# Key-value products and score products of a linear-attention kernel in four quarters of 32 columns

## The chip, the cores and the metric

One NeuronCore of a Trainium2 chip runs the whole program. The metric is the device time of one execution in microseconds. TensorE multiplies; VectorE (DVE), ScalarE (ACT) and GpSimd (POOL) work on what it leaves in PSUM, its accumulator memory of eight banks; SyncE (SP) issues the transfers.

## The reference

Three blocks follow one another. The change is in the first, a linear attention with a decay of its own for each step and key dimension (4 batches, 8 heads, 768 steps, head size 48):

```python
for t in range(S):
    state = alpha[:, :, t, :, None] * state + np.einsum('bhd,bhe->bhde', k[:, :, t], v[:, :, t])
    y[:, :, t] = np.einsum('bhd,bhde->bhe', q[:, :, t], state)
```

Its output x (4 x 768 x 384) goes to a block that mixes tokens: theta = x @ w_theta, z_r = x cos theta and z_i = x sin theta, y = w_tok_r z_r + w_tok_i z_i, u = x + y, x2 = u + relu(u @ w_ch). The last block is a gated one: h = relu(x2 @ w_in), half of it normalised and mixed over tokens by w_spatial, times the other half, @ w_out.

## The kernel before

**Tiling.** The attention runs in 24 chunks of 128 steps, g = 0 to 23, six to a batch (c = g mod 6). Heads are taken in four pairs, a head at partitions 0 to 47 and its partner at 64 to 111. Inside a chunk the recurrence is three products. Scores: keys times queries, 128 x 128 for each head, masked to the past by VectorE. Key-values: keys transposed times values, what the chunk adds to the state. Attend: queries times the state (L455), plus masked scores times values (L464).

**Forms.** These products are plain float32 and use parts of TensorE's array. A matmul whose weights have 32 columns and whose output stands on 32 partitions uses a column tile; one that contracts over 48 rows from partition 0 or 64 uses a row tile. L455 and L464 already go in quarters of 32 columns. L441 (key-values) goes in halves of 64 columns, one per head of the pair; L429 (scores) takes all 128 columns, in two row tiles, one per head, which write to two banks. The large products of the later blocks are split by hand into high and low parts, three fp32r matmuls each (L525 token mix, L481 angles, L557 channel mix).

**Order.** Each engine's order is written out by hand, and semaphores tie the engines. TensorE's loop over chunks: for g below 12 `turn_k(g)` (transposes of the keys, L419) and `scores(g)` stand before the token mix of that chunk; then `token_mix`, `keys_values(g)` (not for c = 5), `attend(g)`; from chunk 11 on the next chunk's `scores(g + 1)` follow here; then `channel_mix`, `transpose_x` (L472), from chunk 11 on `turn_k(g + 1)`, token mix and `angles(g)`. In chunks with c = 0 the second token mix uses z of the chunk just before.

**Who waits.** After the key-values (semaphore kv_made) VectorE adds the carried state and decays it (L1042, L1045), and ScalarE spreads it for the next chunk's L455. After the scores (scored) VectorE masks (L1029), which L464 waits for (masked). Scores need the queries scaled by POOL (L1344, q_scaled). From the angles of a chunk VectorE and ScalarE make sines and cosines and z (L1067, L814), of which POOL takes the low part (L1357, z_lo), and token mix waits for z_lo. POOL also takes the low part of u (L1364, u_lo) for channel mix. POOL, like each engine, runs in its written order.

Of the kernel before, what the change touches and what calls it, by code (L numbers as in the profile page):

```python
# [19 lines left out]
BATCH, HEADS, SEQ, HD = 4, 8, 768, 48  # L20
# [34 lines left out]
PASSES = ((0, 0), (0, 1), (1, 0))  # L55

AHEAD = 2 * CHUNKS
TOKEN_HALVES = tuple(slice(32 * i, 32 * i + 32) for i in range(4))


def ring_uses():
# [54 lines left out]
def need(engine, sem, value):  # L116
    if value > 0:
        engine.wait_ge(sem, value)


def build(nc, akq, v_in, w_theta, w_tok_rT, w_tok_iT, w_ch, w_in, w_spT, b_sp, w_out, out, x2_dram):
    ctx = ExitStack()
    with ctx:
# [41 lines left out]
        V = [r(f"v{i}", [D]) for i in range(2)]  # L165
# [17 lines left out]
        K = [t[:, SCAN:SCAN + PAIRS * P].rearrange("p (q t) -> p q t", q=PAIRS) for t in AKQ]  # L183
        Q = [t[:, SCAN + PAIRS * P:].rearrange("p (q t) -> p q t", q=PAIRS) for t in AKQ]
# [31 lines left out]
        psS = ctx.enter_context(nc.psum_tensor("psS", [P, 2, PAIRS, P], F32))  # L216
# [48 lines left out]
        def akq_of(g):  # L265

            return (g, 1) if g < 3 else ((g + 1) % 2, (g + 1) // 2)
# [7 lines left out]
        def link(g):  # L275

            return g // CHUNKS * LINKS + g % CHUNKS
# [134 lines left out]
        def _(pe):  # L412
# [9 lines left out]
            def scores(g):  # L422
                s = akq_of(g)[0]
                pe.wait_ge(q_scaled, g + 1)
                need(pe, masked, g)
                for p in range(PAIRS):
                    for h in range(2):
                        rows = slice(64 * h, 64 * h + HD)
                        mm = pe.matmul(psS[:, h, p, :], K[s][rows, p, :], Q[s][rows, p, :],  # L429
                                       start=True, stop=True)  # L430
                mm.then_inc(scored, 1)

            def keys_values(g):
                if g % CHUNKS == LINKS:
                    return
                pe.wait_ge(v_arrived[g % 2], 16 * (g // 2 + 1))
                pe.wait_ge(kT_copied, link(g) + 1)
                for p in range(PAIRS):
                    for h in range(2):
                        rows = slice(64 * h, 64 * h + 64)  # L440
                        mm = pe.matmul(psK[rows, HD * p:HD * (p + 1)], kT[:, p, rows],  # L441
                                       V[g % 2][:, HD * (2 * p + h):HD * (2 * p + h + 1)], start=True, stop=True)
                mm.then_inc(kv_made, 1)

            def attend(g):
                s, c = g % 2, g % CHUNKS
                need(pe, xT_lo, g)
                need(pe, xT_kept, g)
                if c:
                    pe.wait_ge(state_made, link(g))  # L450
                if c:
                    for p in range(PAIRS):
                        pr = slice(2 * HD * p, 2 * HD * (p + 1))
                        for rows in TOKEN_HALVES:
                            mm = pe.matmul(psO[rows, pr], Q[akq_of(g)[0]][:, p, rows], S[c % 2][:, p, :],  # L455
                                           start=(p == 0), stop=False, skip_group_check=True)
                    mm.then_inc(asked, 1)
                pe.wait_ge(v_arrived[s], 16 * (g // 2 + 1))
                pe.wait_ge(masked, g + 1)
                for p in range(PAIRS):  # L460
                    for h in range(2):
                        e = slice(HD * (2 * p + h), HD * (2 * p + h + 1))
                        for rows in TOKEN_HALVES:
                            mm = pe.matmul(psO[rows, e], probs[:, h, p, rows], V[s][:, e],  # L464
                                           start=(c == 0 and p == 0 and h == 0),
                                           stop=(p == PAIRS - 1 and h == 1), skip_group_check=True)
                mm.then_inc(attended, 1)
# [100 lines left out]
            for c in range(CHUNKS):  # L568
                if c == 0:
                    turn_k(0)  # L570
                    keep_busy(WARM[1])
                scores(c)
                if c == 0:
                    keep_busy(WARM[2])
                if c:
                    first_mix(FIRST_UNITS[c - 1], range(CT), Z_LOW)
                    turn_k(c)
                if c == 1:
                    pe.wait_ge(theta_lo, 1)
                if c:  # L580
                    angles(c - 1, 0)
                keys_values(c)
                attend(c)
                if c < CHUNKS - 1:
                    first_mix(FIRST_UNITS[c], range(CT), Z_HIGH)
                    transpose_x(c)
                else:
                    first_mix(FIRST_UNITS[c], (0,), Z_HIGH)
                    transpose_x(c)
                    first_mix(FIRST_UNITS[c], (1, 2), Z_HIGH)  # L590
                    first_mix(FIRST_UNITS[c], range(CT), Z_LOW)
            angles(CHUNKS - 1, 0)
            for b in range(BATCH - 1):
                for c in range(CHUNKS):
                    g = (b + 1) * CHUNKS + c
                    ya, yb = units(b, c)
                    n = tile_of(b, c)
                    if g < AHEAD:
                        turn_k(g)
                        scores(g)  # L600
                    if g == CHUNKS:
                        first_mix(ya, range(CT), Z_HIGH)
                    else:
                        token_mix(ya)
                    keys_values(g)
                    attend(g)
                    if AHEAD <= g + 1 < ALL:
                        scores(g + 1)
# [876 lines left out]
```

## Time and profile before

| | |
|---|---|
| median of 3 runs | 583.84 us |
| the runs | 583.84, 799.13, 583.73 us |
| the profiled execution | 583.59 us |
| its span, first to last instruction | 581.9 us |
| TensorE (PE) busy | 567.8 us, 98% |
| VectorE busy | 395.5 us, 68% |
| ScalarE busy | 247.3 us, 42% |
| GpSimd busy | 225.9 us, 39% |
| matmul records | 5665 |

The profiled execution is 1.7 us longer than its span; the rest lies before the first and after the last instruction. A busy time is a union of spans, and matmuls overlap, so a block's busy time is not the sum of its matmuls. In a row of TensorE, `128*32 128x48` is a weight tile of 128 rows by 32 columns and a streamed tile of 128 rows by 48 columns. `x64` counts records; a float32 matmul of the attention's products has two.

### The profile page before, as it was taken

How to read it: one execution, taken by the hardware profiler on the slowest of the kernel's cores; microseconds unless marked ns; L12 is line 12 of the kernel's file. 1: busy time of each engine (PE TensorE's matmuls, PEld its weight loads, DVE VectorE, ACT ScalarE, POOL GpSimd, SP SyncE). 2: the span in 40 equal slices, each digit the busy share in tenths (PEclk: the TensorE clock that was granted, in tenths of full speed). 3: DMA queues.
4: the chain of work that ended last, by engine and by line, in shares of the span. 5: the costliest groups of instructions: out<-in, count | busy, mean ns of one | idle time of the engine just before them, and what ended most of it. 6: DMA issues, size and time to landing. Idle time of an engine off the chain costs nothing.

```text
span 581.9 us, 13427 instructions
## 1 busy us (share of the span) xinstructions
PE 567.8 (98%) x5665; PEld 540.4 (93%) x5665; DVE 395.5 (68%) x627; ACT 247.3 (42%) x462; POOL 225.9 (39%) x184
## 2 busy tenths in 40 slices
PE   6899999999999999999999999999999999999997
PEld 5688899999999999999999989998999899989997
DVE  7988997787766766766644279977537752776253
ACT  2767565453544544544453135822432243134210
POOL 2465343342422522422513047363813471347131
PEclk9999999999999999999999999999999999999999
DMA  8953222322322332323033180200220022002002
GB/s 310 319 190 114 93 70 69 111 70 70 109 70 69 115 115 88 111 70 109 3 109 123 40 285 2 82 1 0 83 83 0 1 82 81 1 1 83 1 0 82
DMA packets 21228, 49.67 MB, mean 85 GB/s; under 512 B 1712, under 2 KB 16816, under 8 KB 20656
## 3 DMA queue, kind: packets, MB, share of 16 engines
q1 hardware_dynamic: 21168, 48.81, 24.3%
q8 instruction: 45, 0.74, 0.5%
q14 instruction: 15, 0.12, 0.1%
HBM read 39.37 MB, written 9.44 MB: 84 GB/s over the span
## 4 chain that ended last, share of the span: by engine, by line
PE 83%; DVE 9%; ACT 4%; issue 2%; POOL 2%; DMA 1%; SPq 0%; DVEq 0%; ACTq 0%
PE psY L525 20%; PE psC L557 6%; PE psC L481 5%; PE psY L700 4%; PE psY L651 4%; PE psY L661 3%; PE psS L429 3%; PE psF L641 3%; PE psS L700 3%; PE psF L700 3%; PE psY L641 2%; PE psS L651 2%; PE psS L661 2%; PE psF L661 2%; PE psF L455 2%
## 5 line engine op out<-in xcount | busy, mean ns | idle before, releaser
L1357 POOL TENSOR_TENSOR z_lo<-cos_sin,z_hi 128x768 fp32r<-128x768 f32 x23 | 43.9, 1907 | 88.6 <-ACT z_hi L814 88.6
L1431 POOL TENSOR_TENSOR gated_lo<-raw_gated,gated_hi 128x384 fp32r<-128x384 f32 x32 | 35.9, 1128 | 70.3 <-ACT gated_hi L956 69.2
L1344 POOL TENSOR_TENSOR akq<-akq 128x512 f32<-128x512 f32 x23 | 27.4, 1192 | 69.9 <-DVE akq L1023 69.9
L1364 POOL TENSOR_TENSOR u_lo<-u_f,u_hi 128x384 fp32r<-128x384 f32 x24 | 28.3, 1207 | 47.0 <-ACT u_hi L819 47.0
L525 PE MATMUL psY<-tok_r_hi,z_hi 128*128 128x384 f32 x123 | 43.2, 351 | 0.1
L525 PE MATMUL psY<-tok_i_hi,z_lo 128*128 128x384 f32 x123 | 41.2, 335 | 0.0
L525 PE MATMUL psY<-tok_i_lo,z_hi 128*128 128x384 f32 x123 | 41.2, 335 | 0.0
L525 PE MATMUL psY<-tok_i_hi,z_hi 128*128 128x384 f32 x123 | 41.2, 335 | 0.0
L525 PE MATMUL psY<-tok_r_hi,z_lo 128*128 128x384 f32 x123 | 41.1, 335 | 0.0
L525 PE MATMUL psY<-tok_r_lo,z_hi 128*128 128x384 f32 x123 | 41.1, 334 | 0.0
L956 ACT ACTIVATE gated_hi<-raw_gated 128x384 fp32r<-128x384 f32 x32 | 16.4, 526 | 57.9 <-DVE raw_gated L1266 57.3
L1425 POOL TENSOR_TENSOR vn_lo<-raw_vn,vn_hi 128x512 fp32r<-128x512 f32 x24 | 33.7, 1423 | 17.0 <-ACT vn_hi L934 17.0
L1004 DVE TENSOR_TENSOR_SCAN after<-akq,restart 128x516 f32<-128x516 f32 x24 | 30.7, 1280 | 6.9 <-DMA akq<-akq 6.7
L1023 DVE TENSOR_TENSOR_SCAN akq<-akq,rtotal 128x516 f32<-128x516 f32 x24 | 33.2, 1384 | 0.8
L1029 DVE TENSOR_TENSOR scores<-psS,mask 128x1024 f32<-128x1024 f32 x24 | 29.2, 1219 | 6.4 <-PE psS L429 6.4
L1067 DVE TENSOR_TENSOR cos_sin<-x,cos_sin 128x768 f32<-128x768 f32 x23 | 23.4, 1020 | 12.7 <-ACT cos_sin L803 12.6
L1056 DVE SCALAR_TENSOR_TENSOR psC<-turns,psC 128x384 f32<-128x384 f32 x24 | 13.3, 554 | 25.4 <-ACT turns L794 25.3
L429 PE MATMUL psS<-akq 48*128 48x128 f32 x384 | 27.9, 285 | 1.1 <-DVE akq L1099 0.6
L1418 POOL TENSOR_TENSOR moments<-moments,minus_half 128x1 f32<-128x1 f32 x24 | 17.9, 747 | 28.2 <-DVE moments L1193 27.8
L1085 DVE SCALAR_TENSOR_TENSOR u_f<-psC,u_f 128x384 f32<-128x384 f32 x22 | 12.1, 552 | 24.3 <-PE psC L557 24.3
L800 ACT ACTIVATE cos_sin<-turns 128x384 f32<-128x384 f32 x24 | 12.6, 524 | 37.3 <-DVE turns L1062 37.1
L934 ACT ACTIVATE vn_hi<-raw_vn 128x512 fp32r<-128x512 f32 x24 | 14.2, 626 | 31.6 <-DVE raw_vn L1214 24.0
(307 smaller groups left out, 1829.3 us busy)
## 6 DMA issues: line engine op xcount, KB each, us to landing
akq<-akq SPq DMA_DIRECT2D x22, 770.0 KB, 4.6
v<-v_in SPq DMA_DIRECT2D x24, 192.0 KB, 5.0
x_dram<-u_f SPq DMA_DIRECT2D x8, 576.0 KB, 3.7
out<-ot SPq DMA_DIRECT2D x24, 192.0 KB, 1.9
raw_x<-x_dram SPq DMA_DIRECT2D x3, 1152.0 KB, 5.1
raw_tok_r<-w_tok_rT SPq DMA_DIRECT2D x6, 384.0 KB, 7.0
raw_tok_i<-w_tok_iT SPq DMA_DIRECT2D x6, 384.0 KB, 8.1
raw_sp<-w_spT SPq DMA_DIRECT2D x4, 576.0 KB, 6.2
```

The costliest lines, as they stand in the source:

```text
L429: mm = pe.matmul(psS[:, h, p, :], K[s][rows, p, :], Q[s][rows, p, :], start=True, stop=True)
L525: mm = pe.matmul(psY[:, j, 0:HALF], Z[s][l][:, q, tile(j)], W[m][:, s, half(h)], start=(s == 0 and q == 0 and n == 0), stop=(s == CHUNKS - ...
L557: mm = pe.matmul(bank[:, 0:HALF], WC[l][:, j, tile(m_out)], U[m][:, j, :], start=(j == 0 and k == 0), stop=(j == CT - 1 and k == 2))
L651: mm = pe.matmul(banks[n % RING][:, 0:D], GA[l][:, j, tile(i)], WO[m][:, j, :], start=(j == 0 and k == 0), stop=(j == GT - 1 and k == 2))
L661: mm = pe.matmul(banks[n % RING][:, 0:HALF], WN[l][:, j, tile(j_out)], X2[m][:, j, half(h)], start=(j == 0 and k == 0), stop=(j == CT - 1 ...
L700: mm = pe.matmul(banks[n % RING][:, 0:HALF], factor(k, l, c, i), WS[part][:, k, c], start=(not GROWS[k] and c == 0 and m == 0), stop=(c == ...
L1004: dve.tensor_tensor_scan(after[:, ::-1], ALPHA[s][:, ::-1], restart[:, ::-1], 1.0, ALU.mult, ALU.add).then_inc(after_made, 1)
L1023: dve.tensor_tensor_scan(ALPHA[s], ALPHA[s], rtotal[:, 1:], rtotal[:, 0:1], ALU.mult, ALU.add).then_inc(decayed, 1)
L1029: dve.tensor_tensor(probs[:].rearrange("p h q t -> p (h q) t"), psS[:].rearrange("p h q t -> p (h q) t"), mask[:].unsqueeze(1).to_broadcas ...
L1357: pool.tensor_tensor(Z[c][1][:], trigs[g % 2][:], f(Z[c][0][:]), ALU.subtract).then_inc(z_lo, 1)
L1425: pool.tensor_tensor(lo, raw, f(hi), ALU.subtract).then_inc(vn_lo, 1)
L1431: pool.tensor_tensor(GA[1][:, j, half(h)], ug[:, j, half(h)], f(GA[0][:, j, half(h)]), ALU.subtract).then_inc(g_lo, 1)
```

## The change

The scores of a head, one matmul with 128 weight columns (128 key steps), become four with 32 columns each; each quarter is written to 32 partitions of the same bank, and inside a quarter the two heads of the pair follow one another. The key-values of a pair, two matmuls of 64 columns, become four of 32. What is computed, the semaphores, the places in PSUM and the other engines' instructions stay. The constant is renamed. One line more moves L429 to L430; L441, L455 and L464 keep their numbers.

```diff
--- before.py
+++ after.py
@@ -55,7 +55,7 @@
 PASSES = ((0, 0), (0, 1), (1, 0))
 
 AHEAD = 2 * CHUNKS
-TOKEN_HALVES = tuple(slice(32 * i, 32 * i + 32) for i in range(4))
+QUARTERS = tuple(slice(32 * i, 32 * i + 32) for i in range(4))
 
 
 def ring_uses():
@@ -424,10 +424,11 @@
                 pe.wait_ge(q_scaled, g + 1)
                 need(pe, masked, g)
                 for p in range(PAIRS):
-                    for h in range(2):
-                        rows = slice(64 * h, 64 * h + HD)
-                        mm = pe.matmul(psS[:, h, p, :], K[s][rows, p, :], Q[s][rows, p, :],
-                                       start=True, stop=True)
+                    for to in QUARTERS:
+                        for h in range(2):
+                            rows = slice(64 * h, 64 * h + HD)
+                            mm = pe.matmul(psS[to, h, p, :], K[s][rows, p, to], Q[s][rows, p, :],
+                                           start=True, stop=True)
                 mm.then_inc(scored, 1)
 
             def keys_values(g):
@@ -436,10 +437,9 @@
                 pe.wait_ge(v_arrived[g % 2], 16 * (g // 2 + 1))
                 pe.wait_ge(kT_copied, link(g) + 1)
                 for p in range(PAIRS):
-                    for h in range(2):
-                        rows = slice(64 * h, 64 * h + 64)
+                    for q, rows in enumerate(QUARTERS):
                         mm = pe.matmul(psK[rows, HD * p:HD * (p + 1)], kT[:, p, rows],
-                                       V[g % 2][:, HD * (2 * p + h):HD * (2 * p + h + 1)], start=True, stop=True)
+                                       V[g % 2][:, HD * (2 * p + q // 2):HD * (2 * p + q // 2 + 1)], start=True, stop=True)
                 mm.then_inc(kv_made, 1)
 
             def attend(g):
@@ -451,7 +451,7 @@
                 if c:
                     for p in range(PAIRS):
                         pr = slice(2 * HD * p, 2 * HD * (p + 1))
-                        for rows in TOKEN_HALVES:
+                        for rows in QUARTERS:
                             mm = pe.matmul(psO[rows, pr], Q[akq_of(g)[0]][:, p, rows], S[c % 2][:, p, :],
                                            start=(p == 0), stop=False, skip_group_check=True)
                     mm.then_inc(asked, 1)
@@ -460,7 +460,7 @@
                 for p in range(PAIRS):
                     for h in range(2):
                         e = slice(HD * (2 * p + h), HD * (2 * p + h + 1))
-                        for rows in TOKEN_HALVES:
+                        for rows in QUARTERS:
                             mm = pe.matmul(psO[rows, e], probs[:, h, p, rows], V[s][:, e],
                                            start=(c == 0 and p == 0 and h == 0),
                                            stop=(p == PAIRS - 1 and h == 1), skip_group_check=True)
```

TensorE at chunk 13, from the end of the token mix to the channel mix, first as it was. `akq` holds decays, keys and queries, `psF` the banks psK and psO, `psS` the scores' two banks; counts here are matmuls.

```order
L525 MATMUL psY<-tok_i_hi,z_lo 128x384
L441 MATMUL psF<-v_89,kT 64x48 [waits kT_copied,v_in0]
L441 MATMUL psF<-v_89,kT 64x48 x7
L455 MATMUL psF<-state_93,akq_87 32x96 [waits state_made,xT_kept,xT_lo]
L455 MATMUL psF<-state_93,akq_87 32x96 x15
L464 MATMUL psF<-v_89,scores 32x48 [waits masked,v_in0]
L464 MATMUL psF<-v_89,scores 32x48 x31
L429 MATMUL psS<-akq_86 128x128 [waits masked,q_scaled]
L429 MATMUL psS<-akq_86 128x128 x7
L557 MATMUL psC<-u_hi,ch_hi 128x384 [waits angled,x2_made,u_lo]
```

And as it is in the changed kernel:

```order
L525 MATMUL psY<-tok_i_hi,z_lo 128x384
L441 MATMUL psF<-v_89,kT 32x48 [waits kT_copied,v_in0]
L441 MATMUL psF<-v_89,kT 32x48 x15
L455 MATMUL psF<-state_93,akq_87 32x96 [waits state_made,xT_kept,xT_lo]
L455 MATMUL psF<-state_93,akq_87 32x96 x15
L464 MATMUL psF<-v_89,scores 32x48 [waits masked,v_in0]
L464 MATMUL psF<-v_89,scores 32x48 x31
L430 MATMUL psS<-akq_86 32x128 [waits masked,q_scaled]
L430 MATMUL psS<-akq_86 32x128 x31
L557 MATMUL psC<-u_hi,ch_hi 128x384 [waits angled,x2_made,u_lo]
```

Nothing changes its place; the run of short matmuls between the token mix and the channel mix grows from 64 to 96, and L441 now has the output shape of L455 and L464 behind it.

The same engine in chunk 12, the first of a batch, where L455 is left out since the state starts at nothing, and where the second token mix, which follows the channel mix, waits for z_lo of chunk 11:

```order
 L525 MATMUL psY<-tok_i_lo,z_hi 128x384
 L525 MATMUL psY<-tok_i_hi,z_lo 128x384
-L441 MATMUL psF<-v_89,kT 64x48 [waits kT_copied,v_in0]
-L441 MATMUL psF<-v_89,kT 64x48 x7
+L441 MATMUL psF<-v_89,kT 32x48 [waits kT_copied,v_in0]
+L441 MATMUL psF<-v_89,kT 32x48 x15
 L464 MATMUL psF<-v_89,scores 32x48 [waits v_in0,masked,xT_kept,xT_lo]
 L464 MATMUL psF<-v_89,scores 32x48 x31
-L429 MATMUL psS<-akq_86 128x128 [waits masked,q_scaled]
-L429 MATMUL psS<-akq_86 128x128 x7
+L430 MATMUL psS<-akq_86 32x128 [waits masked,q_scaled]
+L430 MATMUL psS<-akq_86 32x128 x31
 L557 MATMUL psC<-u_hi,ch_hi 128x384 [waits angled,x2_made,u_lo]
 L557 MATMUL psC<-u_lo,ch_hi 128x384
```

Both edited blocks stand between the angles of chunk 11, from which z_lo comes, and that token mix; the waits stay at the first matmul of each block.

## Rows read from the trace of the kernel before

**Rows 1.** The page: span and busy shares
```profile
span 581.9 us, 13427 instructions
...
PE 567.8 (98%) x5665; PEld 540.4 (93%) x5665; DVE 395.5 (68%) x627; ACT 247.3 (42%) x462; POOL 225.9 (39%) x184
```

**Rows 2.** The page, chain that ended last, by engine and by line
```profile
PE 83%; DVE 9%; ACT 4%; issue 2%; POOL 2%; DMA 1%; SPq 0%; DVEq 0%; ACTq 0%
PE psY L525 20%; PE psC L557 6%; PE psC L481 5%; PE psY L700 4%; PE psY L651 4%; PE psY L661 3%; PE psS L429 3%; PE psF L641 3%; PE psS L700 3%; PE psF L700 3%; PE psY L641 2%; PE psS L651 2%; PE psS L661 2%; PE psF L661 2%; PE psF L455 2%
```

**Rows 3.** Windows by stage: us, busy us, clock, DMA share
```profile
10.00:60.00 50.00, 44.56 (x858) 39.27 (x857) 45.02 (x64) 35.44 (x69) 25.87 (x16) 1.00 0.65 223
...
130.00:300.00 170.00, 169.77 (x2319) 162.27 (x2318) 117.03 (x168) 78.96 (x159) 54.52 (x37) 1.00 0.25 86
```

**Rows 4.** Chain in time, 10 to 60 us by line, one piece later
```profile
by line: issue 13.3%; DVE scores L1029 11.5%; DVE after L1004 11.4%; DVE akq L1023 10.4%; DVE cos_sin L1067 6.3%; DVE akq L1012 5.4%; ACT cos_sin L803 5.3%; DVE xT_lo L1050 5.3%; ACT cos_sin L800 5.2%; DVE psC L1059 4.6%; DVE turns L1062 4.
...
75.31 0.75 PE psS L429 x9
```

**Rows 5.** What TensorE waited for: us, times, longest
```profile
PE psC L481 <- DVE xT_lo L1050: 2.4, 3, 1.1
```

**Rows 6.** L441 and L429 from 75 us: ns, first and last start
```profile
L441 PE MATMUL psF<-v,kT x224: 222/222/258, 79.7 to 281.2; 128*64 128x48 f32 x112
...
L429 PE MATMUL psS<-akq x272: 272/272/373, 75.2 to 283.8; 48*128 48x128 f32 x136
```

**Rows 7.** TensorE in windows of 30 to 90 ns, chunk 13
```profile
160.94 0.29 PE L455 MATMUL psF<-state,akq 128*32 128x96 f32 x4
...
160.94 0.37 PE L455 MATMUL psF<-state,akq 128*32 128x96 f32 x8
...
160.34 0.26 PE L441 MATMUL psF<-v,kT 128*64 128x48 f32 x2
...
162.42 0.38 PE L429 MATMUL psS<-akq 48*128 48x128 f32 x2
```

**Rows 8.** Order of time, chunk 13: start us, busy us, count
```profile
160.34 0.67 PE L441 MATMUL psF<-v,kT 128*64 128x48 f32 x16
160.94 0.87 PE L455 MATMUL psF<-state,akq 128*32 128x96 f32 x32
161.62 0.86 PE L464 MATMUL psF<-v,scores 128*32 128x48 f32 x64
162.42 1.16 PE L429 MATMUL psS<-akq 48*128 48x128 f32 x16
163.51 0.44 PE L557 MATMUL psC<-u_hi,ch_hi 128*128 128x384 f32 x1
```

**Rows 9.** These lines in chunk 13: ns min/median/max
```profile
L441 PE MATMUL psF<-v,kT x16: 222/222/257, 160.3 to 160.8; 128*64 128x48 f32 x16
...
L455 PE MATMUL psF<-state,akq x32: 246/246/270, 160.9 to 161.6; 128*32 128x96 f32 x32
...
L464 PE MATMUL psF<-v,scores x64: 206/206/206, 161.6 to 162.3; 128*32 128x48 f32 x64
...
L429 PE MATMUL psS<-akq x16: 272/272/373, 162.4 to 163.3; 48*128 48x128 f32 x16
```

**Rows 10.** Order of time, chunk 12, wait for z_lo
```profile
150.44 1.84 POOL L1357 TENSOR_TENSOR z_lo<-cos_sin,z_hi 128x768 fp32r<-128x768 f32 x1 [5.81 <-ACT z_hi L814]
...
151.68 0.60 PE L419 MATMUL psF<-ident,akq 128*128 128x128 f32 x4
...
152.33 0.44 PE L525 MATMUL psY<-tok_r_hi,z_hi 128*128 128x384 f32 x1
```

**Rows 11.** Order of time, chunk 22, wait for scaled queries
```profile
277.38 4.33 POOL L1364 TENSOR_TENSOR u_lo<-u_f,u_hi 128x384 fp32r<-128x384 f32 x3 [4.81 <-ACT u_hi L819]
...
281.67 1.19 POOL L1344 TENSOR_TENSOR akq<-akq 128x512 f32<-128x512 f32 x1
...
282.91 1.16 PE L429 MATMUL psS<-akq 48*128 48x128 f32 x16
```

## The prediction

> **What bounds the kernel now.** I read the page first: TensorE is busy 98% of the span [rows 1]. The chain of waits says the same: 83% of the way to the end is TensorE, with the two edited lines small in it, L429 at 3% [rows 2]. But an average hides stages, so I next read the windows by stage and the chain of the stretch from 10 to 60 us. From 130 us on TensorE is busy nearly all the time; between 10 and 60 us it has idle time and VectorE is as full; the granted clock is 1.00 (its 2.4 GHz level) in both stretches, so the clock is no term of this sum [rows 3]. And the chain in order of time there is VectorE and ScalarE work line after line; the edited lines come into it first with the scores of chunk 7, at 75.3 us [rows 4]. What TensorE waits for, apart from the constants at the very start most of all VectorE's xT_lo, is a few us, nearly all in the start-up [rows 5].
>
> So a microsecond saved on TensorE counts after 75 us and not before. The edited work ends at 284 us. From 75 us there are 112 key-value matmuls, 14 blocks of 8, and 136 score matmuls, 17 blocks of 8 [rows 6]. All float32 matmuls here show as two records each (8 instructions, 16 records).
>
> **How fast short matmuls go.** The narrow windows on chunk 13 show records starting in rounds: at L455 four start within the window's 35 ns (four column tiles), and in one 0.1 us later there are eight; at L441 and at L429 it is two [rows 7]. A block's busy time [rows 8] less the duration of its last record [rows 9] is the stretch between its first and last start:
> - L455 (32 columns of weights, 96 streamed, 8 rounds): 0.87 - 0.246 = 0.624 us, less 0.02 us for steps inside a round and 0.02 us for the first load, over 7: 0.083 us a round.
> - L464 (32, 48 streamed, 16 rounds): 0.86 - 0.206 = 0.654, less 0.02, over 15: 0.042 us.
> - L441 (64, 48 streamed, 8 rounds): 0.67 - 0.222 = 0.448, less 0.04 for the first load (its longest record is 257 ns, the others 222), over 7: 0.058 us.
> - L429 (128, 128 streamed, 8 rounds of two row halves): 1.16 - 0.272 = 0.888, less 0.10 for the first load, over 7: 0.112 us.
>
> From L455 and L464, a round costs 0.85 ns per streamed column plus little; with 64 weight columns it is the load that decides (0.058 us against 0.042 us for the same 48 columns).
>
> Second, going from one shape of tile to another costs a drain. From the last start of L441 to the first of L455 is 0.15 us, where L455 to L464 (same shape, 128x32) takes only 0.06 us [rows 8, 9].
>
> **The change, part by part.**
>
> Key-values. 8 matmuls of 64 columns become 16 of 32, 32 records in the same 8 rounds, now of four. That is L464's shape, so a round falls from 0.058 to 0.042 us: 8 x 0.016 = 0.13 us. The block now has the shape of L455 and L464 behind it, so the drain and L455's first load go as well. Before: L441 starts 160.34, L464 starts 161.62, 1.28 us for both blocks. After: 0.02 for the first load + 8 x 0.042 + 8 x 0.083 = 1.02 us. Gain 0.26 us a block, of which 0.13 is the rounds and 0.13 the seam. If writing another bank (psK, then psO) breaks the seam, only 0.13 is left; that is the low bound.
>
> Scores. 8 matmuls of 128 columns become 32 of 32, 64 records. If all eight tiles (two row halves by four quarters) run together, that is again 8 rounds; a round streams the same 128 columns, 128 x 0.85 = 0.109 us against 0.112. Nearly no gain in the rounds. The first load is a quarter as long (0.02 us for 0.10). Against that the last round now takes 8 starts instead of 2, at some 7 ns each (four came within 35 ns) 0.04 us more before the drain. Sum: 0.08 + 8 x 0.003 - 0.04 = 0.06 us a block; I take 0.05. No row shows row halves and column quarters at once; the nearest are L429 (halves together) and L455 (quarters together), and I take eight because both dimensions run in parallel by themselves. From above the cost is bounded by four at a time, 16 rounds: 16 x 0.109 - 8 x 0.112 = +0.85, less 0.06 for the load and step terms: +0.79 us a block.
>
> What passes on to the end. Blocks before 75 us: nothing, VectorE's chain covers them; that cover is not thin (ten of its operations between two chunks). Chunk 12 (and 18 like it): L525 waits for z_lo, which POOL ends at 152.28 and the matmul starts at 152.33, while the last transpose ahead of it started at 152.0 (151.68 + 0.60 - 0.27) and would have let it go 0.2 us later, as L429's last lets L557 go [rows 8, 10]. That chain comes from the angles of the chunk before, so whatever TensorE saves in the key-values and scores of these two chunks becomes waiting. Chunk 22: POOL ends the queries at 282.86, the scores start 282.91, and POOL was held up by three u_lo operations that hang on TensorE's work before this chunk's key-values [rows 11]; the saving of this block of key-values is lost too. The other transfers, VectorE, ScalarE and POOL streams are unchanged, and SP's queue too.
>
> Sum: key-values 14 - 3 = 11 blocks x 0.26 = 2.9 us; scores 17 - 2 = 15 blocks x 0.05 = 0.8 us. Together 3.7 us. The profiled execution took 583.59 us (span 581.9, 1.7 outside it), 0.25 under the median shown, 583.84: 583.6 - 3.7 = 579.9, against the median 580.1. I forecast 580.0 us, 0.7% less. The bounds of the small terms (seam kept or broken, score round 0.107 to 0.112) make 579.0 to 581.8.
>
> A rule that speaks against the change: many more matmuls are issued, and L464's 64 records start within 0.654 us, 10.4 ns apart [rows 8]. The Trainium skill says otherwise ("TensorE: Matmul & The Clock Gate", the section on why the gap is not 53.3 ns): starts never come closer than about 25 ns however small the matmul; "TensorEngine Tiling (Array Packing)", Instruction Overhead, likewise warns against taking a tiling factor where the moving side is already small. The trace disagrees with it for tiles in different columns. By that floor the 32 records of a key-value block would take 0.80 us where they now take 0.45 for sixteen.
>
> The same TensorE page (Part 3, packing) says that row and column tiles compose, sixteen together at 10.6 times one; no run here shows it yet, and no number above uses it.
>
> **Rivals.**
> 1. Row halves and quarters don't combine: four tiles at a time, 16 rounds a score block. +0.79 x 17 = +13.4, less 2.9 and less 2 x 0.26 for chunks 12 and 18, where TensorE is then late itself: +10, 593.7 us. For it: no row has eight at a time. Against it: L429's halves share all columns and L455's quarters share all rows, without loss.
> 2. The slower end: the alternation of halves inside each quarter breaks the overlap, so that only two records are in flight, 32 rounds a block. Then 32 x 0.109 - 8 x 0.112 = +2.6, less the load, +2.5 x 17 = +43: 623 us. The point from which this mechanism decides: the key-values give 2.9 / 17 = 0.17 us a block and the load 0.05, so two rounds more than 8 eat it up, which is a mean of 6.4 records a round instead of eight.
> 3. A spacing between starts that cannot shrink: it stays the 30 ns that L441's 16 records show (0.448 over 15), because the run of short matmuls is now 96 long and was 64. Then a key-value block takes 32 x 0.030 = 0.96 us for 0.60, a score block 64 x 0.030 = 1.92 for 0.89: 14 x 0.36 + 17 x 1.03 = +22.5: 606 us. Against it, the 10.4 ns of L464. The skill's floor named above is this mechanism; by its 25 ns, an estimate, the sum would be about 598.
> 4. Partly eight: TensorE's queue runs short behind a round of eight, or one tile lags, 0.05 to 0.45 us a score block: 581.8 to 588.
> 5. The change does less than it says: the seam stays and scores gain nothing. 11 x 0.13 = 1.4: 582.2, inside case 4's range.
>
> **How the numbers follow.** Forecast case (579.0 to 581.8): 0.70. Cases 4 and 5 (to 588): 0.12. Rival 1: 0.12, about 594, a third of its spread passes 595. Rivals 2 and 3: 0.04. Under 579.0, more start-up gain than I see: 0.02. Range 578.8 to 588.0 holds 0.82. A difference of 2% (572 and 595.5) is about what a measurement of this kernel can tell from no change: faster 0.01, slower 0.04 + 0.12/3 = 0.08, the rest 0.91.
>
> **What would show it.** In the changed profile: L441 with 32 records, L455 starting about 0.36 us after L441 (0.60 now); the scores block with 64 records in about 0.83 us between first and last start (0.89 now), the next matmul 1.03 to 1.04 us after its first; narrow windows with eight records in a round; a longer wait for z_lo in chunks 12 and 18; the start-up unchanged up to 75 us, and the period between the key-values of chunks 13 and 14 at 13.2 us instead of 13.55. Wrong would be a score block of 1.7 us or more (rival 1), or starts 25 ns apart (rival 3).

## The result: 2% slower, from a term that the sum did not have

| | before | after |
|---|---|---|
| median of the runs beside each other | 583.79 us (4 runs) | 595.25 us (4 runs, 594.94 to 596.77) |
| ratio after / before | | 1.020, 95% interval 1.0187 to 1.0212 |
| profiled execution, span | 581.9 us | 595.0 us |
| recorded TensorE matmuls | 5665 | 7137 |

One execution of the kernel before, at 799.13 us, was disturbed and is left out of the ratio. The forecast was 580.0 us, with a range of 578.8 to 588.0, so the result lies outside it on the slow side. The kernel is slower clear of the noise; whether by more than 2% is not decided, since the interval reaches from 1.87% to 2.12%. The profiled execution, 596.77 us, was the longest of the four, 1.5 us over their median.

The page of the kernel after; the lines answer to [rows 1, 2].

```profile
span 595.0 us, 16371 instructions
...
PE 572.0 (96%) x7137; PEld 541.4 (91%) x7137; DVE 395.9 (67%) x627; ACT 247.3 (42%) x462; POOL 225.8 (38%) x184
...
PEclk9789999999999999999999999999999999999999
...
q8 instruction: 56, 0.92, 0.7%
...
PE 84%; DVE 4%; ACT 4%; issue 3%; POOL 2%; DMA 2%; SPq 1%; DVEq 0%; ACTq 0%
```

TensorE's share falls from 98% to 96% with 1472 matmul records more (736 matmuls): it stands still somewhere. The clock line has a 7 and an 8 near the start. And q8, the queue that brings TensorE's instructions, moved 56 packets, where the page of the kernel before says `q8 instruction: 45, 0.74, 0.5%`.

Next, a steady chunk: order of time on TensorE in chunk 13 (start us, busy us, line, tiles, count), which answers to [rows 8].

```profile
170.11 0.55 PE L441 MATMUL psF<-v,kT 128*32 128x48 f32 x32
170.47 0.84 PE L455 MATMUL psF<-state,akq 128*32 128x96 f32 x32
171.13 0.86 PE L464 MATMUL psF<-v,scores 128*32 128x48 f32 x64
171.92 1.16 PE L430 MATMUL psS<-akq 48*32 48x128 f32 x64
173.01 0.44 PE L557 MATMUL psC<-u_hi,ch_hi 128*128 128x384 f32 x1
```

From the first key-value start to L464 it is 1.02 us, where it was 1.28: the forecast to the hundredth. From the scores to L557 it is 1.09 us, as before; 1.03 to 1.04 was forecast. The narrow window at the start of the scores, and their durations in this chunk (ns min/median/max), answer to [rows 7, 9]:

```profile
171.92 0.34 PE L430 MATMUL psS<-akq 48*32 48x128 f32 x8
...
L430 PE MATMUL psS<-akq x64: 269/269/293, 171.9 to 172.8; 48*32 48x128 f32 x64
```

Eight records start within 0.06 us: two row halves and four quarters do run together. So the steady state is what was forecast or a little worse, a period of 13.26 us between key-value blocks (chunks 13 to 16) for 13.55 before. The 13 us must come from elsewhere. What TensorE waited for (us in total, times, longest), which answers to [rows 5]:

```profile
PE psF L464 <- issue: 5.1, 2, 2.7
PE psS L430 <- issue: 4.8, 5, 1.2
...
PE psC L557 <- issue: 2.0, 1, 2.0
PE psY L525 <- POOL z_lo L1357: 0.6, 2, 0.3
PE psF L464 <- DVE scores L1029: 0.4, 1, 0.4
```

"Issue" is waiting for nothing that the profile shows. There are three groups of it, eight waits and 11.9 us together, inside blocks of matmuls that have all their operands: seven of 0.9 to 2.7 us and a short one of 0.5 us at 15.4 us; the list of the kernel before has none of these. The waits for z_lo in chunks 12 and 18 grew, as forecast. Where the stalls are, in order of time (the last column is the idle time ahead):

```profile
19.93 0.38 PE L464 MATMUL psF<-v,scores 128*32 128x48 f32 x16
23.05 1.19 PE L464 MATMUL psF<-v,scores 128*32 128x48 f32 x48 [2.74 <-issue]
...
143.18 0.33 PE L557 MATMUL psC<-u_hi,ch_lo 128*128 128x384 f32 x1
145.51 0.44 PE L557 MATMUL psC<-u_hi,ch_hi 128*128 128x384 f32 x1 [1.99 <-issue]
...
250.62 0.84 PE L430 MATMUL psS<-akq 48*32 48x128 f32 x36
252.70 0.66 PE L430 MATMUL psS<-akq 48*32 48x128 f32 x28 [1.24 <-issue]
...
265.47 0.84 PE L430 MATMUL psS<-akq 48*32 48x128 f32 x35
267.39 0.66 PE L430 MATMUL psS<-akq 48*32 48x128 f32 x29 [1.08 <-issue]
...
280.18 0.84 PE L430 MATMUL psS<-akq 48*32 48x128 f32 x35
282.02 0.66 PE L430 MATMUL psS<-akq 48*32 48x128 f32 x29 [1.00 <-issue]
...
294.79 0.84 PE L430 MATMUL psS<-akq 48*32 48x128 f32 x34
296.54 0.67 PE L430 MATMUL psS<-akq 48*32 48x128 f32 x30 [0.91 <-issue]
```

In four chunks running the stall comes after 36, 35, 35 and 34 of the 64 score records: in the same place of the instruction stream, not at a random time. From one of these stalls to the next TensorE has 505, 505 and 504 records of loads and matmuls.

**Where the 13.1 us of span come from**, by the start of the key-value block in both traces. Chunk 7: 86.43 against 79.68, +6.75, the start-up (up to 1 us of it can be chance: three kernels below whose chunks 0 to 6 are in the old form reach chunk 7 at 80.3 to 80.7 us in their traces). Chunk 10: 126.98 against 120.92, +6.1, the steady gain. Chunk 12: 156.93 against 147.15, +9.8, the stall at 145 us. Chunk 19: 248.81 against 240.14, +8.7, the gain again. From there to the end +4.4: four stalls whose spacing between starts is 1.50, 1.35, 1.26 and 1.18 us, 5.3 in sum, less four chunks of gain.

### The profile page after: what moved, and what is told of

Read it like the earlier page. It is cut to its first block, busy times and chain, and to the rows that moved or that the text cites. A ratio compares the mean times of both kernels' runs of the same rounds, so it can differ in the third digit from the quotient of the medians.

```text
span 595.0 us, 16371 instructions
## 1 busy us (share of the span) xinstructions
PE 572.0 (96%) x7137; PEld 541.4 (91%) x7137; DVE 395.9 (67%) x627; ACT 247.3 (42%) x462; POOL 225.8 (38%) x184
## 4 chain that ended last, share of the span: by engine, by line
PE 84%; DVE 4%; ACT 4%; issue 3%; POOL 2%; DMA 2%; SPq 1%; DVEq 0%; ACTq 0%
PE psY L525 18%; PE psC L481 6%; PE psC L557 6%; PE psY L700 4%; PE psY L651 4%; PE psS L430 4%; PE psY L661 3%; PE psF L641 3%; PE psS L700 3%; PE psF L700 3%; PE psY L641 2%; PE psY L499 2%; PE psF L464 2%; PE psS L651 2%; PE psS L661 2%
## 5 line engine op out<-in xcount | busy, mean ns | idle before, releaser
L525 PE MATMUL psY<-tok_r_hi,z_hi 128*128 128x384 f32 x123 | 43.4, 353 | 0.7 <-POOL z_lo L1357 0.6
L525 PE MATMUL psY<-tok_r_lo,z_hi 128*128 128x384 f32 x123 | 41.2, 335 | 0.0
L525 PE MATMUL psY<-tok_i_hi,z_lo 128*128 128x384 f32 x123 | 41.2, 335 | 0.0
L525 PE MATMUL psY<-tok_i_lo,z_hi 128*128 128x384 f32 x123 | 41.2, 335 | 0.0
L525 PE MATMUL psY<-tok_r_hi,z_lo 128*128 128x384 f32 x123 | 41.1, 335 | 0.0
L525 PE MATMUL psY<-tok_i_hi,z_hi 128*128 128x384 f32 x123 | 41.1, 334 | 0.0
L430 PE MATMUL psS<-akq 48*32 48x128 f32 x1536 | 31.4, 290 | 5.1 <-issue 4.8
L1029 DVE TENSOR_TENSOR scores<-psS,mask 128x1024 f32<-128x1024 f32 x24 | 29.3, 1221 | 10.4 <-PE psS L430 10.2
L1004 DVE TENSOR_TENSOR_SCAN after<-akq,restart 128x516 f32<-128x516 f32 x24 | 30.2, 1259 | 5.5 <-DMA akq<-akq 5.4
L430 PEld LDWEIGHTS psS<-akq 48*32 48x32 f32 x1536 | 23.2, 111 | 9.9 <-issue 8.4
```

Source lines behind the costliest of these rows:

```text
L430: mm = pe.matmul(psS[to, h, p, :], K[s][rows, p, to], Q[s][rows, p, :], start=True, stop=True)
L525: mm = pe.matmul(psY[:, j, 0:HALF], Z[s][l][:, q, tile(j)], W[m][:, s, half(h)], start=(s == 0 and q == 0 and n == 0), stop=(s == CHUNKS - ...
L1004: dve.tensor_tensor_scan(after[:, ::-1], ALPHA[s][:, ::-1], restart[:, ::-1], 1.0, ALU.mult, ALU.add).then_inc(after_made, 1)
```

## The theories

A (instruction supply). q8 moved 0.92 MB in 56 packets, 16 KB each. The trace has 14274 weight loads and matmuls and 222 other records on TensorE, 14496; the kernel before has 11552. In units of 256 that is 56.6 and 45.1, for 56 and 45 transfers, so a transfer holds about 256 of TensorE's instructions. A float32 matmul shows as two loads and two matmuls, four instructions. Before, the four blocks of a chunk in one stretch are 8 + 16 + 32 + 8 = 64 matmuls, 256 instructions in 3.2 us. After, 16 + 16 + 32 + 32 = 96 matmuls, 384 instructions in 2.9 us: more than one transfer's worth. If the next one is not there, TensorE stands still in the middle of a block. The records of the queues between 250 and 253 us have such a transfer:

```profile
q8 instruction: 1, 0.02, 2.5%
```

It starts at 250.1 us, and TensorE goes on at 252.70; with the three stalls after it a transfer starts at 264.9, 279.7 and 294.2, and TensorE goes on 2.5, 2.3 and 2.4 us later. Under A a stall depends on where the boundary of a transfer falls in the stretch, so unrelated instructions ahead of everything must move it.

B (the new shapes). 48*32 matmuls in eight tiles are themselves slow now and then, or the clock falls for them. Then padding changes nothing, the part with the eight tiles keeps its whole loss, and matmuls of the old shape never stall.

C (start-up). The loss of the start-up is TensorE's own work on a path that the prediction called VectorE's, stalls or not.

## Experiments

Ratios are to the kernel before, in runs on the same chip, with 95% intervals.

**Each part alone.** The key-values in quarters with the scores as before:

```
                 for p in range(PAIRS):
-                    for h in range(2):
-                        rows = slice(64 * h, 64 * h + 64)
+                    for q, rows in enumerate(TOKEN_HALVES):
...
```

> The key-values alone in quarters, the scores as before. Theory A (TensorE runs out of instructions: they arrive in transfers of 16 KB, 45 before and 56 after, and a run of short matmuls now uses one up faster than the next arrives): the run of short matmuls grows only from 64 to 72, so few or no stalls; the key-value gain of 0.26 us a block on 11 blocks shows, 580 to 582 us. Theory B (the key-values' new shape is itself what costs, by what it does to the start-up or the clock): 590 us or more. By my prediction's terms: 580.9.

Measured: 582.0 us (12 runs), 0.9973 [0.9961, 0.9985]. The page and the waits:

```profile
q8 instruction: 47, 0.77, 0.6%
...
PE psF L471 <- issue: 2.0, 1, 2.0
```

The steady period is 13.27 us, so this half brings all of the gain. It is at the upper end of what was expected. One stall of 2.0 us stands in the start-up; chunk 7 begins at 80.5 us for 79.7, but the traces of the three kernels with the old start-up named above are as late without a stall there, so this trace does not show that the stall cost anything.

The scores in quarters alone, with key-values as before:

```
                 for p in range(PAIRS):
-                    for h in range(2):
-                        rows = slice(64 * h, 64 * h + HD)
-                        mm = pe.matmul(psS[:, h, p, :], K[s][rows, p, :], ...
+                    for to in TOKEN_HALVES:
+                        for h in range(2):
+                            rows = slice(64 * h, 64 * h + HD)
+                            mm = pe.matmul(psS[to, h, p, :], K[s][rows, p, to], ...
```

> The scores alone in quarters, the key-values as before; the run of short matmuls is 88 long. Theory A: stalls in which TensorE waits for nothing the profile shows, fewer and shorter than with both edits, 583 to 592 us, depending on where the transfers' borders fall. Theory B: 583, no change. Theory C (eight tiles at a time are slow by themselves, in rounds): all the loss is here, and evenly, 0.5 us or more in every score block.

Measured: 594.06 us (4 runs), 1.0169 [1.0147, 1.0191]. Its waits, and its start-up window (us, busy us, clock, DMA share):

```profile
PE psS L430 <- issue: 4.4, 5, 1.7
PE psF L465 <- issue: 1.9, 1, 1.9
PE psC L558 <- issue: 1.6, 2, 0.8
...
10.00:60.00 50.00, 43.69 (x1047) 38.24 (x1049) 41.81 (x56) 31.52 (x62) 24.39 (x15) 0.93 0.59 205
```

The loss is with the scores, larger than the 583 to 592 us expected, in other places than in the full change (15.5, 37.3, 168.6, 183.3 and 251.5 us) although the score block is the same code. That tells against B, not yet decisively.

**Moving the boundary.** The full change, with a few matmuls of one column behind the warm-up, before any work; the loop runs 8 times (32 instructions) or 24 times (96):

```
             keep_busy(WARM[0])
+            for i in range(8):
+                pe.matmul(psY[QUARTERS[i % 4], 0, 0:1], ident[:, QUARTERS[i % 4]], ident[:, 0:1],
+                          start=True, stop=True)
```

> The changed kernel with 8 one-column float32 matmuls more (32 records) right after the first ten warm-up matmuls; the work and the order behind stay, only the place of each later instruction within its 16 KB transfer moves. Theory A: the stalls move; by a simple count of instructions the four stalls of 1.2 to 1.5 us from 250 us on and the one at 145 us go, so 7 us less, 586 to 590 us. Any theory in which the stalls hang on the matmuls themselves (C), on semaphores or on data: 595 as before, stalls at the same blocks.

> The same with 24 such matmuls (96 records). Theory A: stalls move to other chunks, by the count to those between 150 and 210 us, four or five of 1.2 to 1.5 us, none from 240 us on; total near 594 plus or minus 3. Other theories: 595 with the stalls where they were.

Measured: 8 matmuls more make the kernel 7.8 us faster, 587.43 us, 1.0058 [1.0044, 1.0071]. 24 more give 593.17 us, 1.0157 [1.0141, 1.0173]. Chunk 19 with the 8, in order of time:

```profile
243.96 0.63 PE L430 MATMUL psS<-akq 48*32 48x128 f32 x20
245.15 0.90 PE L430 MATMUL psS<-akq 48*32 48x128 f32 x44 [0.56 <-issue]
```

Eight matmuls are 16 matmul records, and the stall comes after 20 score records where it came after 36: 16 earlier, exactly. In the three chunks behind it, 19, 19 and 18 for 35, 35 and 34. The stall at 145 us is gone. The late ones became shorter (0.56, 0.19, 0.27 and 0.28 us idle); it had been expected that they would go, and they did not, though the time fell within the expected 586 to 590. With 24 the boundary, 48 records earlier, falls ahead of the scores there: no stall from 240 us on. Its start-up has seven of them, and four later chunks that had none now have one, 14, 14, 15 and 16 records before the block's end:

```profile
171.51 0.45 PE L430 MATMUL psS<-akq 48*32 48x128 f32 x14 [1.49 <-issue]
...
185.97 0.45 PE L430 MATMUL psS<-akq 48*32 48x128 f32 x14 [0.85 <-issue]
...
200.72 0.45 PE L430 MATMUL psS<-akq 48*32 48x128 f32 x15 [1.25 <-issue]
...
215.82 0.45 PE L430 MATMUL psS<-akq 48*32 48x128 f32 x16 [1.60 <-issue]
```

B falls here: the same code in the same chunks stalls or not by what was issued 150 us before.

**Can matmuls of the old shape stall?** The kernel before, with 24 one-column matmuls (96 instructions) ahead of the scores of chunks 12 to 23:

```
                 need(pe, masked, g)
+                for i in range(24 if g >= AHEAD else 0):
+                    pe.matmul(psS[TOKEN_HALVES[i % 4], 0, 0, 0:1], ident[:, TOKEN_HALVES[i % 4]], ...
```

> The kernel before, every key-value and score matmul in its old form, with 24 one-column float32 matmuls (96 instructions) more ahead of the scores of chunks 12 to 23. Their own time: 12 rounds of 0.03 to 0.04 us, 0.4 us a block, 12 blocks: +5 us, 589. Theory A: on top of it stalls of 0.5 to 1.8 us between short matmuls in some of these chunks, with nothing waited for, as in the changed kernel, and 591 to 597 in sum. If the stalls belong to the new forms: none, 589.

Measured: 593.62 us (4 runs), 1.017 [1.0145, 1.0195]; of it 12 x 0.45 = 5.4 us are the fillers' own time. In order of time:

```profile
220.76 0.94 PE L432 MATMUL psS<-akq 48*128 48x128 f32 x11 [1.25 <-issue]
...
291.09 0.30 PE L427 MATMUL psS<-ident 128*32 128x1 f32 x14 [1.38 <-issue]
```

A 48*128 score block of the old kernel stalls after 5 of its 16 records. The stall belongs to the number of instructions in a short time, not to a shape. The second of these stalls, 1.38 us, has half the granted clock behind it: 0.50 from 291.9 to 295.3 us.

**Thinning the stretch.** The full change, with the scores of the next chunk issued behind the channel mix (L557) and no longer straight behind L464, so that no stretch has all four blocks:

```
-                    if AHEAD <= g + 1 < ALL:
-                        scores(g + 1)
                     channel_mix(n, g)
+                    if AHEAD <= g + 1 < ALL:
+                        scores(g + 1)
```

> The changed kernel with the next chunk's scores (chunks 12 to 23) put behind the channel mix instead of before it, so that nine long matmuls part the run of 96 short ones into 64 and 32. Same matmuls, same number of instructions. Theory A (instructions arrive too slowly for the dense run): the stalls from chunk 11 on go (7 to 8 us), those of the start-up stay, 586 to 590 us. Theory C (the matmuls themselves): 595, or a little more for two more changes of shape.

Measured: 588.86 us (4 runs), 1.0095 [1.0076, 1.0113]. Waits on issue: L464 6.1 us in two (4.4 the longest), both in the start-up, where the scores don't go by this line, and L430 1.1 us in two. After 60 us one stall is left (0.5 us idle, at 144.4). So the late stalls need the dense stretch, and nearly all that this kernel loses lies in the start-up.

**The start-up taken out.** The full change from chunk 7 on, chunks 0 to 6 as before:

```
-                    for to in QUARTERS:
+                    for to in QUARTERS if g > 6 else (slice(0, P),):
...
+                    n = 4 if g > 6 else 2
+                    for q in range(n):
+                        rows = slice(P // n * q, P // n * (q + 1))
...
```

> Quarters only from chunk 7 on, chunks 0 to 6 in the old form. Theory A: the start-up is as before (the scores of chunk 7 start near 75.2 us), so its 7 us don't arise; the 864 instructions fewer also move the borders by 96 instructions, and by the count the later stalls fall out too: 580 to 583 us, the forecast's own figure. If the start-up's loss had another cause than the old chunks' new form, 587 or more.

Measured: 584.31 us (10 runs), 1.0006 [0.9998, 1.0015]. Chunk 7 begins at 79.9 us, as before: the start-up's loss is gone. But three stalls remain (162.4, 203.3 and 217.9 us; the longest 1.3 us idle), at places that the full change did not have. The idle time understates them, since a matmul's record covers the first 0.27 us of a pause: by the time to the next line, five score blocks in a row, chunks 13 to 17, are 0.3 to 1.7 us long over 1.09, 3.3 us together. That is the key-values' gain; 580 to 583 had been expected, on the belief that few would be left. If that is the boundary again, 24 instructions should shift it: the same kernel with 6 of the padding matmuls.

> Quarters from chunk 7 on with 6 one-column matmuls (24 instructions) more at the start. Theory A: the three stalls of that run at 162, 203 and 218 us (2.4 us together) shrink or go, 582 to 583.5 us. If stalls don't hang on the place in the transfer: 584.3.

Measured: 581.53 us (4 runs), 0.9949 [0.9929, 0.9969]. The three stalls are gone, and one short wait on issue, at 230.2 us, is left. It came out under the expected 582 to 583.5:

```profile
PE psC L560 <- issue: 0.3, 1, 0.3
```

**Fewer instructions for the scores.** The scores in halves of 64 columns, 16 matmuls for 32 (`for to in (slice(0, 64), slice(64, P)):`), key-values in quarters everywhere:

> Key-values in quarters, scores in halves of 64 columns (four tiles at a time, 8 rounds, 64 instructions a block where the quarters have 128 and the old form 32). Theory A: between the key-values alone and both in quarters; by the rounds 0.02 to 0.05 us a score block saved, by the count few short stalls, 581 to 586 us.

Measured: 585.35 us (10 runs, 581.27 to 588.08), 1.0009 [0.9986, 1.0032]. The scores block takes 1.034 us to the next line for 1.09: halves give the 0.06 us that quarters were forecast to give. In the trace three stalls are left (22.9, 30.2 and 164.4 us), but that execution took only 581.87 us; most of the others took 583 to 588 us, at a mean granted clock of 0.994 to 0.997 for its 1.00, and what they lost no trace shows. The same with only queries 64 to 127 for the second half of the keys, from chunk 1 on; this leaves out scores that the mask removes anyway:

> As the run with halves, but from chunk 1 on the second half of the keys (steps 64 to 127) is multiplied only with queries 64 to 127; the mask sets the rest to zero anyway. Half the rounds stream 64 columns instead of 128: 4 x 0.05 = 0.2 us a score block less, 15 blocks, 3 us: 578 to 582 us if instructions keep up; denser instructions may take part of it back.

Measured: 582.41 us (12 runs), 0.9987 [0.9964, 1.0011]; the block 1.02 us, so 0.014 us for a quarter less of streamed columns. The expectation of 0.2 us a block was wrong: it took half of the rounds to stream only 64 columns. The measured time fits both halves running in every round, with the longer one setting its time.

Halves from chunk 7 on only:

> Key-values in quarters and scores in halves, both from chunk 7 on only. As the one before, less 15 x 0.06 = 0.9 for the scores' first load: 580.2, if no border of an instruction transfer falls badly; with one or two stalls of 0.4 to 0.8 us up to 582.

Measured: 581.52 us (6 runs), 0.9959 [0.9942, 0.9975], with two stalls of 0.1 us, at 176.9 and 255.8 us; its wait of 0.5 us at 162.7 is one for POOL's scaled queries.

**The best of it.** Key-values in quarters from chunk 7 on, scores as before everywhere (the edit above without its first line):

> Key-values in quarters from chunk 7 on only, scores in the old form throughout. The start-up is that of the kernel before; no stall in the late chunks, as with the key-values alone. 584.0 less 11 x 0.26 = 581.1; 580.5 to 582.

Measured: 580.76 us (6 runs), 0.9943 [0.9929, 0.9957], no wait on issue in any block. Chunk 13:

```profile
159.56 0.55 PE L444 MATMUL psF<-v,kT 128*32 128x48 f32 x32
159.92 0.84 PE L458 MATMUL psF<-state,akq 128*32 128x96 f32 x32
160.58 0.86 PE L467 MATMUL psF<-v,scores 128*32 128x48 f32 x64
161.38 1.16 PE L430 MATMUL psS<-akq 48*128 48x128 f32 x16
162.47 0.45 PE L560 MATMUL psC<-u_hi,ch_hi 128*128 128x384 f32 x1
```

1.02 us for the key-value part and the old 1.09 us for the scores. It beats both kernels of the case, by 0.6% against the kernel before; its interval overlaps those of the two others from chunk 7 on (halves; quarters with the 6).

**All fourteen traces together.** Count TensorE's records in order of time: loads, matmuls and its 222 others. In the traces of the two kernels and the twelve runs above TensorE stands idle 54 times for 0.1 us or more without a wait for another engine or a data transfer, and each time the number of records before the pause is 193 more than a multiple of 256: in the changed kernel 449, 705, 1217, 5569, 9409, 9921, 10433 and 10945. So every such stall stands at the edge of one and the same grid of 256 instructions, whatever the shapes around it. Taken in order, one transfer on q8 belongs to each edge. TensorE goes on 2.2 to 2.8 us after the start of that transfer in 52 of the 54. The other two, 3.8 us at 145.5 us in the changed kernel and 3.2 us at 144.4 in the one with the scores moved, have transfers whose packet itself took 2.3 and 1.8 us, for 0.9 to 1.4 us in the 52. And no edge that is passed without a stall is passed less than 2.3 us after the start of its transfer; in the kernel before it is never less than 3.9 us. That is theory A, with nothing left for B.

## Why the prediction was wrong

**Key-values (the first term): right.** L455 starts 0.36 us after L441, both blocks take 1.02 us, gain 0.26 a block, seam included. The quarters of the key-values from chunk 7 on take 3.3 us off (584.05 to 580.76), where the term had 11 x 0.26 = 2.9.

**Scores, rounds of eight: right in kind, the small gain missing.** Eight start together, so rival 1 and 2 fall. But 0.05 us a block did not come: the block measures 0.006 us less than before. From its first to its last start it is 0.886 us, where 0.83 was forecast. The first load and the rounds came as priced: 0.133 us from the first round to the second and 0.109 us for each of the next six. What was missized is the term for the last round, eight starts at some 7 ns each, 0.04 us more than before: in all 13 undisturbed blocks from 80 to 240 us they take 0.098 us, 16 to 17 ns for most of them, which is 0.09 us more and eats the gain. In halves, with half the instructions, the block does give 0.06 us.

**Nothing in the start-up: failed, by up to +6.75 us.** The step said that VectorE's chain covers TensorE before 75 us. The chain in that stretch is now:

```profile
20.31 2.74 issue
23.05 1.22 PE psF L464 x48
...
31.98 0.67 PE psF L464 x61
32.65 2.39 issue
35.32 3.02 PE psY L499 x12
```

Two stalls, and behind them the clock. Windows of the stage (us, busy us, clock, DMA share):

```profile
22.00:41.00 19.00, 14.95 (x338) 12.96 (x338) 10.76 (x17) 11.04 (x23) 7.93 (x5) 0.73 0.67 224
41.00:60.00 19.00, 19.00 (x461) 17.34 (x460) 16.86 (x25) 12.71 (x26) 9.08 (x6) 1.00 0.34 108
```

The granted clock is 0.73 on average from 22 to 41 us, which is part of the time at the 1.2 GHz level, and 1.00 after it, where the kernel before has 1.00 in both; and from 41 to 60 us TensorE is busy all the time, where the kernel before has it busy for 18.10 of these 19 us. The cover was real, since the kernel with key-values alone has a stall of 2.0 us in this stage and comes to chunk 7 no later than kernels with the old start-up. But it was thinner than ten VectorE operations looked: 5 us of stalls and some 10 us at half clock made TensorE the bound of this stage. C, that the added work itself does it, is not needed: at full clock, scores and key-values are no longer than before in time. Removing either stall alone was not tried, so how the 6.75 us divide between stalls, clock and chance is not shown.

**The missing term: the step that failed.** The sum priced every added instruction by the time between starts of short matmuls, and rival 3 doubted only that spacing. No step asked how fast instructions arrive. The added 2944 instructions (16371 - 13427) are 11.5 transfers of 256 (q8 has 11 more), and a chunk grows from one and a half transfers to two: 505 records and 7 others from stall to stall is 512, and the change adds 8 x 4 for the key-values and 24 x 4 for the scores, 128, so it was 384. So a boundary stays at one place of the chunk for many chunks, and when it falls inside the dense stretch, each of them pays 0.9 to 1.2 us. That is why the four late stalls follow each other. Rival 4 came nearest in words ("TensorE's queue runs short behind a round of eight"), but priced it at 0.05 to 0.45 us a block, each block, where it is 1 to 2.7 us in a few. Rival 1's 593.7 us is near the result by chance; its mechanism is refuted by the x8 row.

The Trainium skill, "Runtime: NRT & Kernel Launch", Instruction fetch mechanics, says that instructions come in 16 KiB blocks of 256 by the sequencer's own DMA queue while the current block is executed, and that crossing a block is "mostly hidden". The rows agree on the size (0.92 MB in 56) and not on the hiding: seven stalls of 0.9 to 2.7 us here. At the 10.4 ns between starts that the forecast had read from L464, 128 starts, 256 instructions, go in 1.3 us; that product was never formed.

**The stall at 145 us** costs more than its 2.15 us. Behind it, in order of time:

```profile
146.02 0.52 PE L557 MATMUL psC<-u_hi,ch_lo 128*128 128x384 f32 x1
146.34 0.52 PE L557 MATMUL psC<-u_hi,ch_hi 128*128 128x384 f32 x1
146.66 0.52 PE L557 MATMUL psC<-u_lo,ch_hi 128*128 128x384 f32 x1
```

Starts 0.32 us apart where the line has 0.17 before the stall (143.01 to 143.18). From L557's first start to L525's third it is 6.65 us (142.73 to 149.38), for 2.80 at the same place in the old kernel's trace (136.77 to 139.57): 3.85 more, 2.15 of it the stall and 1.7 the half clock (0.50 granted from 145.9 to 149.3 us). The late stalls, 0.9 to 1.2 us idle, show no such slow matmuls behind them.

**z_lo in chunks 12 and 18: right.** The wait appears with 0.3 us each, in the row above, and chunks 12 and 13 both stand 9.8 us behind the old kernel: nothing gained between.

**How long a stall is, and what stays open.** Since TensorE goes on 2.2 to 2.8 us after the transfer starts, a stall is long where the transfer starts late or where the 256 instructions before it are used up fast. The four late ones start 0.84 to 0.95 us after TensorE has begun the block of 256 before, and TensorE stands idle for 0.9 to 1.2 us. With the 8 matmuls ahead they start within 0.1 us of it, and the stalls are 0.2 to 0.6 us. The two long ones of the start-up start 4.8 and 2.2 us after it, and the stalls are 2.7 and 2.4 us; once started, these transfers are ready in 2.3 and 2.5 us, no slower than the late ones, although the DMA engines are far busier there (share 0.67 against 0.21 from 248 us on). Why a transfer starts later in one place than in another is open: the traces show its start and not when it was asked for. Why the packet at 141.7 us took 2.3 us is open too.

## What to carry to other kernels

Tiling a matmul more finely costs instructions even where it costs no TensorE time: count them over the densest few microseconds. The old kernel issued 256 instructions in 3.2 us there and never stalled, the new one 384 in 2.9 us and did: where more than one 256-instruction transfer is used up, look for stalls (0.1 to 4.4 us in these traces) that move with every instruction put ahead. Take the tiling where it shortens a round or closes a seam between two shapes (the key-values), leave it where the streamed columns set the round (the scores, where quarters gained 0.006 us a block and halves 0.06). And test such a kernel with a few dummy instructions in front: 8 matmuls changed this one from 595.3 to 587.4 us.

## What the hardware showed that was not expected

- Eight float32 tiles (two row halves by four column quarters) start within 0.06 us and run together, 64 records in a block of 0.89 us between first and last start.
- TensorE waits for its own instructions: 16 KB a transfer, 256 instructions, usable 2.2 to 2.8 us after the transfer starts (3.2 and 3.8 us in two of 54 stalls), and every stall at the same place of a grid of 256.
- The stall of 2.0 us at 145 us had a granted clock of 0.50 behind it, from 145.9 to 149.3 us, and so had one of 1.38 us in the old kernel with fillers, from 291.9 to 295.3 us; the stalls of 0.9 to 1.2 us after 250 us had none, nor had those of 1.5 and 1.6 us in the kernel with 24 matmuls ahead. The length of the stall alone does not settle it.
- Half as many streamed columns in one of two halves, a quarter fewer in all, saved 0.014 us a block of 1.03: the longer half sets the time.
